# Routing and experts of the second layer: from one after the other to interleaved

### What is the reference?

```python
def _moe2_ref(x, w_gate, w1, w2):              # x (1536, 512), w1 (8, 512, 1024), w2 (8, 1024, 512), fp32
    cap = N // E                               # 192
    logits = x @ w_gate
    order = np.argsort(-logits.flatten())
    for idx in order:                          # greedy, best logit first
        tok, e = idx // E, idx % E
        if assigned[tok] >= 0 or counts[e] >= cap:
            continue
        assigned[tok] = e
        counts[e] += 1
    for e in range(E):
        mask = assigned == e
        h = np.maximum(x[mask] @ w1[e], 0.0)
        out[mask] = h @ w2[e]
    return out
```

### What was edited?

The experts of layer 2 are no longer worked off by number after the routing but in the order in which they close, and their products are written into PE's list at fixed places between the routing's own.

- For each closed expert `k` a list is made alone (`expert_list` on DVE, `ranks` and `token_ids` on PE, `places` on ACT), as `more` steps between the DVE steps of the next phase. The last two lists follow the last phase.
- SP reads the expert's number from memory and loads its whole `w1` and `w2` (2 MB each) to one of three buffers.
- Products are plain fp32 on the weights as loaded, no high and low parts. Both products of an expert have 192 token columns: 8 tiles of 4 and 4 tiles of 8, so 64 in all, and the second gives the rows transposed, which 8 transposes (2 steps of 4) turn back. With 2 steps of 4 for the tokens' transposes an expert has 68 steps of `expert_products`, and 8 experts have 544.
- `fill(n)` writes the next n steps into the list. Phases 2 to 6 take 12, then 1 + 5 in each of three rounds, 1 + 8 in the fourth, and 4: 43 steps each, 215 in all. The two lists after the last phase take 26 each. The other 277 follow.
- ACT has all copies out of PSUM (relu included), in the same order, and the one-hot of places (12 + 4 activations for each list). DVE takes no part in the products.
- The POOL and ACT work on half a first expert's weights in and before phase 0 is gone. The loops over phases and experts are written out.

```diff
+        TILES = 2 * FC + DC
+        FILL_FROM = 2
+        FILL_END = [12, 12, 2]
+        FILL_PICK, FILL_G, FILL_ROUND, FILL_LAST, FILL_FIT = 12, 1, 5, 8, 4
...
-            for e in range(2):
-                for half in range(2):
-                    load_w(E + e, half, half, UNITS + 2 * e + half)
-
+            load_w(E, 0, 0, UNITS)
             sp.wait_ge(s_acc, 3 + UNITS * NC * TC)
             for c in range(NC):
                 sp.dma_start(x1_dram[c * CH:(c + 1) * CH, :].rearrange("(t p) d -> p t d", p=P),
                              acc[:, c * TC:(c + 1) * TC, :]).then_inc(s_x1, 16)
-            with sp.Fori(1, E // 2) as i:
-                for par in range(2):
-                    for half in range(2):
-                        load_w(i * 2 + (E + par), half, half, i * 4 + (UNITS + 2 * par + half))
+            sp.wait_ge(s_lo1, UNITS + 3)
+            sp.wait_ge(s_lo2, UNITS + 3)
+            for k in range(E):
+                sp.wait_ge(s_num, k + 1)
+                number_k = sp.value_load(number_i[0:1, k:k + 1], min_val=1, max_val=E)
+                if k >= 3:
+                    sp.wait_ge(s_tile, (k - 2) * TILES)
+                sp.dma_start(e_w1[k % 3], w1_v[number_k + (E - 1)]).then_inc(s_ew1[k % 3], 16)
+                sp.dma_start(e_w2[k % 3], w2_v[number_k + (E - 1)]).then_inc(s_ew2[k % 3], 16)
...
-            pool.wait_ge(s_hi1, UNITS + 2)
-            for k in range(DC):
-                ins = pool.tensor_tensor(w1lo[:, 1, k], raw1[:, 1, k], w1hi[:, 1, k].bitcast(F32), ALU.subtract)
-            ins.then_inc(s_lo1, 1)
-            split_lo2(1, UNITS + 1)
             pool.wait_ge(s_x1, 16 * NC)
...
+            def gather(k):
+                pool.wait_ge(s_tid, k + 1)
+                if k >= XS:
+                    pool.wait_ge(s_xt2, 2 * (k - XS) + 2)
                 for a in range(2):
+                    pool.indirect_dma_start(out=xs_rows(k, a), out_offset=None, in_=x1_dram,
+                                            in_offset=bass.IndirectOffsetOnAxis(ap=tid[:, 2 * k + a:2 * k + a + 1], axis=0)
+                                            ).then_inc(s_xs[k % XS], 16)
...
+            for k in range(3):
+                gather(k)
+            scatter(0)
+            gather(3)
+            gather(4)
+            scatter(1)
+            gather(5)
+            scatter(2)
+            gather(6)
+            gather(7)
+            for k in range(3, E):
+                scatter(k)
...
-            split_hi(1, 16 * (E + 1), UNITS + 1, (s_y, 8 + UNITS * NC * TC))
...
+            def places(k):
+
+                base = k * (NT + 4)
+                act.wait_ge(s_list, k * KL + LIST_AT["ninp"])
+                for t in range(NT):
+                    act.activation(place_off[:, t], place[:], ACT.Abs, bias=ninp[:, t:t + 1], scale=1.0).then_inc(s_oh2, 1)
+                    yield
+                for m in range(4):
+                    act.wait_ge(s_oh2, base + 3 * m + 3)
+                    act.activation(place_oh[:, 3 * m:3 * m + 3], place_off[:, 3 * m:3 * m + 3], ACT.Relu, bias=one_f[:], scale=-1.0
+                                   ).then_inc(s_oh2, 1)
+                    yield
...
+            for ph in range(1, PHASES):
+                filled = ph >= FILL_FROM
+                fill(FILL_PICK * filled)
+                one_hot = places(ph - 1)
+                for r in range(2):
+                    fill(FILL_G * filled, one_hot)
+                    fill(FILL_ROUND * filled, one_hot)
+                for _ in one_hot:
+                    pass
+                for r in range(2, ROUNDS):
+                    fill(FILL_G * filled)
+                    fill((FILL_ROUND if r < ROUNDS - 1 else FILL_LAST) * filled)
+                fill(FILL_FIT * filled)
+            for k in range(PHASES - 1, E):
+                fill(FILL_END[0])
+                one_hot = places(k)
+                fill(FILL_END[1], one_hot)
+                for _ in one_hot:
+                    pass
+                fill(FILL_END[2])
+            for _ in tiles:
...
+            def expert_list(k, final):
...
+                dve.wait_ge(s_list, at("avail"))
+                V.tensor_reduce(number[:, k:k + 1], avail[:], AX.X, ALU.max).then_inc(s_list, 1)
+                yield
+                dve.wait_ge(s_list, at("number"))
+                V.tensor_copy(number_i[:, k:k + 1], number[:, k:k + 1]).then_inc(s_num, 1)
+                V.tensor_scalar(sel[:], avail[:], number[:, k:k + 1], None, ALU.is_equal).then_inc(s_list, 1)
+                yield
+                V.scalar_tensor_tensor(waiting[:], avail[:], number[:, k:k + 1], waiting[:], ALU.not_equal, ALU.mult
+                                       ).then_inc(s_list, 1)
+                dve.wait_ge(s_list, at("sel"))
+                V.tensor_tensor(col_e[:], asg[:], bc_e(sel[:]), ALU.mult).then_inc(s_list, 1)
+                yield
+                dve.wait_ge(s_list, at("col_e"))
+                with nc.allow_low_precision("zeros and one 1 are summed"):
+                    V.tensor_reduce(col[:], col_e[:], AX.X, ALU.add).then_inc(s_list, 1)
+                yield
+                dve.wait_ge(s_list, at("col"))
+                dve.wait_ge(s_rank, k + 1)
+                V.tensor_tensor(inq[:], PS[:, 3, 16:16 + NT], col[:], ALU.mult).then_inc(s_list, 1)
+                yield
+                dve.wait_ge(s_list, at("inq"))
+                V.tensor_scalar(ina[:], inq[:], float(HALF), None, ALU.is_gt).then_inc(s_list, 1)
+                yield
+                dve.wait_ge(s_list, at("ina"))
+                V.scalar_tensor_tensor(ninp[:], ina[:], float(HALF), inq[:], ALU.mult, ALU.subtract).then_inc(s_list, 1)
+                V.tensor_tensor(ids[:, :, 1], ina[:], tokid[:], ALU.mult).then_inc(s_list, 1)
+                yield
+                dve.wait_ge(s_list, at("idb"))
+                V.tensor_tensor(ids[:, :, 0], tokid[:], ids[:, :, 1].bitcast(F32), ALU.subtract).then_inc(s_list, 1)
+                yield
+                dve.wait_ge(s_ids, k + 1)
+                V.tensor_copy(tid[:, 2 * k:2 * k + 2], PS[0:HALF, 3, 32:34]).then_inc(s_tid, 1)
...
-                pick(T)
+                more = expert_list(ph - 1, False) if ph else iter(())
+                pick(T, more)
...
+                                f"G{r}{part}", T, False, more if r == 0 and part or r == 1 and not part else iter(()))
+                            more if r == 2 else iter(()))
...
+            for k in range(PHASES - 1, E):
+                for _ in expert_list(k, k == E - 1):
+                    pass
...
+            def ranks(k):
+                pe.wait_ge(s_list, k * KL + LIST_AT["col"])
+                T.matmul(PS[:, 3, 16:16 + NT], tri[:], col[:], start=True, stop=False)
+                for t in range(NT - 1):
+                    ins = T.matmul(PS[:, 3, 17 + t:16 + NT], ones[:], col[:, t:t + 1].to_broadcast([P, NT - 1 - t]), start=False,
+                                   stop=t == NT - 2)
+                ins.then_inc(s_rank, 1)
+
+            def token_ids(k):
+                pe.wait_ge(s_list, k * KL + LIST_AT["ida"])
+                pe.wait_ge(s_oh2, (k + 1) * (NT + 4))
+                for t in range(NT):
+                    ins = T.matmul(PS[0:HALF, 3, 32:34], place_oh[:, t, :], ids[:, t], start=t == 0, stop=t == NT - 1)
+                ins.then_inc(s_ids, 1)
...
+                    pe.wait_ge(s_ew1[k % 3], 16 * (k // 3 + 1))
...
+                            if f == 0 and d % 2 == 0:
+                                pe.wait_ge(s_xc, 2 * k + d // 2 + 1)
+                            if d == 0 and n >= 2:
+                                pe.wait_ge(s_tc, n - 1)
+                            ins = T.matmul(PS[:, 5 + n % 2, 0:CAP], e_w1[k % 3][:, d, f * P:(f + 1) * P], xT[k % 2][:, d, :],
+                                           start=d == 0, stop=d == DC - 1)
+                            if d == DC - 1:
+                                ins.then_inc(s_tile, 1)
+                            yield
+                        if f == 1 and k:
+                            for a in range(2):
+                                y_transposed(k - 1, a)
+                                yield
+                    pe.wait_ge(s_ew2[k % 3], 16 * (k // 3 + 1))
...
+                    for d in range(DC):
+                        n = k * TILES + 2 * FC + d
+                        for f in range(2 * FC):
+                            if f == 0:
+                                pe.wait_ge(s_tc, n - 1)
+                            if d == 0 and f == 2 * FC - 1:
+                                pe.wait_ge(s_tc, n)
+                            ins = T.matmul(PS[:, 5 + n % 2, 0:CAP], e_w2[k % 3][:, f, d * P:(d + 1) * P], hT[f],
+                                           start=f == 0, stop=f == 2 * FC - 1)
+                            if f == 2 * FC - 1:
+                                ins.then_inc(s_tile, 1)
+                            yield
```

(46 more changed lines are left out.)

319 lines of the change are left out of this document (142 added, 177 removed).

### Where does the old version spend its time?

One profiled execution on the slowest core, in us unless ns is written; L12 is line 12 of the kernel. 1 busy time (PEld: TensorE's weight loads), 2 busy tenths in 40 slices (PEclk: granted clock), 3 DMA queues, 4 the chain that ended last, 5 costly groups with the idle time before them and its releaser, 6 DMA issues.

```text
span 1565.4 us, 19234 instructions
## 1 busy us (share of the span) xinstructions
PE 1421.9 (91%) x7330; PEld 1176.4 (75%) x7330; DVE 647.8 (41%) x1561; ACT 343.6 (22%) x523; POOL 188.7 (12%) x187
## 2 busy tenths in 40 slices
PE   8898999999999999999999999999997333299997
PEld 5786888888888888888888888888885222288886
DVE  5445723223233232322323333232234888656663
ACT  5554211212111121121211102112122000034441
POOL 4540201101011010110101101011010200011110
PEclk9879999999999999999999999999999555589999
DMA  7562201011010110101101011010110300046660
GB/s 166 128 151 72 81 1 54 0 54 54 0 54 0 54 54 0 54 0 54 54 0 54 0 54 54 0 54 0 54 54 0 134 0 0 10 138 222 198 217 21
DMA packets 80023, 91.76 MB, mean 59 GB/s; under 512 B 36977, under 2 KB 43121, under 8 KB 79985
## 3 DMA queue, kind: packets, MB, share of 16 engines
q1 hardware_dynamic: 77936, 84.98, 17.2%
q0 software_dynamic: 2048, 6.29, 1.3%
HBM read 84.97 MB, written 6.29 MB: 58 GB/s over the span
## 4 chain that ended last, share of the span: by engine, by line
PE 86%; DVE 7%; issue 2%; POOL 1%; DMA 1%; ACT 1%; SPq 1%; DVEq 0%; POOLq 0%; ACTq 0%
PE PS L1302 26%; PE PS L1304 26%; PE PS L1303 26%; PE PS L1370 2%; PE PS L1256 2%; DVE G L1022 1%; PE PS L1237 1%; PE PS L1227 1%; DMA kp<-in_kT 1%; DVE xlo L873 0%; DVE thr L1020 0%; POOL klo L449 0%; DVE lo L1033 0%; PE PS L1393 0%; PE PS L1373 0%
## 5 line engine op out<-in xcount | busy, mean ns | idle before, releaser
L1302 PE MATMUL PS<-xhi,w1hi 128*128 128x512 f32 (+1 forms) x1024 | 371.8, 363 | 1.4 <-DVE xlo L1088 1.3
L1304 PE MATMUL PS<-xhi,w1lo 128*128 128x512 f32 (+1 forms) x1024 | 370.6, 362 | 0.0
L1303 PE MATMUL PS<-xlo,w1hi 128*128 128x512 f32 (+1 forms) x1024 | 370.5, 362 | 0.0
L1302 PE MATMUL PS<-w2hi,hhi 128*128 128x512 f32 (+1 forms) x896 | 349.5, 390 | 0.0
L1304 PE MATMUL PS<-w2hi,hlo 128*128 128x512 f32 (+1 forms) x896 | 349.3, 390 | 0.0
L1303 PE MATMUL PS<-w2lo,hhi 128*128 128x512 f32 (+1 forms) x896 | 349.0, 390 | 0.0
L633 ACT ACTIVATE hhi<-PS 128x512 fp32r<-128x512 f32 (+1 forms) x256 | 135.9, 531 | 906.7 <-PE PS L1304 905.5
L879 DVE SCALAR_TENSOR_TENSOR hlo<-PS,hhi 128x512 fp32r<-128x512 f32 (+1 forms) x256 | 155.4, 608 | 410.5 <-ACT hhi L633 408.7
L895 DVE SCALAR_TENSOR_TENSOR acc<-PS,prob_e,acc 128x512 f32<-128x512 f32 x180 | 135.1, 751 | 333.4 <-PE PS L1304 333.4
L1302 PEld LDWEIGHTS PS<-xhi,w1hi 128*128 128x128 f32 x1024 | 194.7, 190 | 34.7 <-issue 1.6
L1303 PEld LDWEIGHTS PS<-xlo,w1hi 128*128 128x128 f32 x1024 | 194.8, 190 | 30.7
(11 more groups left out here) (201 smaller groups left out, 881.9 us busy)
## 6 DMA issues: line engine op xcount, KB each, us to landing
raw<-in_w SPq DMA_DIRECT2D x64, 1024.0 KB, 5.5
vs<-in_v SPq DMA_DIRECT2D x16, 192.0 KB, 3.1
x_rows<-acc SPq DMA_DIRECT2D x3, 1024.0 KB, 10.3
vw<-in_v SPq DMA_DIRECT2D x16, 120.0 KB, 3.0
qs<-in_qT SPq DMA_DIRECT2D x4, 384.0 KB, 5.9
kp<-in_kT SPq DMA_DIRECT2D x4, 384.0 KB, 6.7
raw<-in_qT SPq DMA_DIRECT2D x4, 384.0 KB, 4.0
raw<-in_kT SPq DMA_DIRECT2D x4, 384.0 KB, 4.9
```

The lines of the kernel that those rows point to most:

```text
L1302: T.matmul(o, whi, xh, start=first, stop=False)
L1303: T.matmul(o, whi, xl, start=False, stop=False)
L1304: return T.matmul(o, wlo, xh, start=False, stop=last)
```

### How long did it take before?

| | us |
|---|---|
| median of 3 runs | 1572.35 (1562.14 to 1572.5) |
| the profiled execution, its own time | 1567.13 |
| its span, first to last instruction | 1565.4 |
| mean granted TensorE clock | 0.935 of full speed |
| PE busy | 1421.9 |
| DVE busy | 647.8 |
| first step of the routing starts | 1212.09 |
| last product of the experts starts | 1557.03 |

### What was predicted before the run?

Bound: the routing by DVE's chain, the experts by PE. Terms -7.6 + 1.5 + 11.5 + 3.5 - 84.4 + 0.5 = -75.0 from the profiled 1567.1 give 1492.1, as a median 1497; range 1472 to 1540.

### Faster or slower?

The edit saved 4.0% of the run time.

Four runs of the changed kernel took 1497.0 to 1507.91 us, median **1505.76**; four of the kernel before on the same chip 1571.03 (1562.14 to 1572.5). The ratio is 0.9597, 95% interval 0.9541 to 0.9652. The medians differ by 65.3 us, where 75 were forecast. The profiled execution took 1507.91 us, with a span of 1506.2.

The account below looks back on a forecast made before the run.

Parts of the forecast that it names:

- Phase 0: First routing phase: without POOL's two splits, which slow DVE's steps, it falls from 27.2 to 19.6 us, -7.6.
- Phase 1: Routing phase with the first list and no steps: id products wait for ACT's activations, +1.5 us, bounds 0.3 and 4.
- The step: Expert products: a plain product of 192 columns costs 0.328 us by columns, 0.335 a step, 22.8 an expert.
- Filled phases: Phases 2 to 6, with 43 steps in PE's pauses: +2.3 us each, +11.5 for five, not under +0.3 a phase.
- The term of the pick: Pick in phases 2 to 6: 12 steps and the ranks overfill a pause of 3.82 us, +1.2 a phase.
- The term that failed was ACT's: PE's wait for ACT's 16 activations: +0.3 us in each of phases 2 to 6, 1.4 at each last list.
- The clock's rise: Start of phase 2: 7 us at half speed before full clock, +3.5 us, bounds 2 and 10.
- The clock did swing: Rival, filled phases: short pauses make the clock go back and forth, +43 us, 1540; chance 7%.
- PE was not late everywhere: Rival, filled phases: PE comes late everywhere, 27 to 30 us a phase instead of 21.9, 1528; chance 14%.
- A clock that stays low: Rival, filled phases: low clock throughout, 39 us a phase, slower, 1599 with slow lists; chance 5%.
- missing weights: Rival, phases: steps wait for rows or weights not yet there, about 1570, no change; chance 5%.
- hidden columns: Rival, expert products: columns hide behind the weight load, 0.111 us a product, about 1425; chance 2%.

Follow-up runs that it names:

- e4: The changed kernel with no expert steps placed in the routing phases, all 544 after the last list; two executions took 1572.54 and 1596.29 us.
- e6: The kernel before, with POOL's two splits beside phase 0 cut to 4 of 512 columns; 1562.49 us beside 1562.13.
- e1: The changed kernel with the 12 id products of a list after the third round's steps instead of the second's; 1490.49 us, ratio 0.9498.
- e5: The changed kernel with both expert products on 96 instead of 192 token columns; 1491.92 us in one run, before 1562.13.
- e8: e2 with 8 steps instead of 12 in each pick, 20 more steps standing after the routing; 1498.7 us, ratio 0.9556.
- e2: e1 with 24 steps instead of 12 between ranks and ids of the two last lists; 1479.07 us, ratio 0.9432.
- e10: e2 with a small unused iota on POOL after its last partition_all_reduce; 1474.4 us over six runs, ratio 0.9403.
- e3: The changed kernel with a list's one-hot made by one DVE instruction instead of 16 ACT activations; 1504.66 us, ratio 0.9555.
- e9: The changed kernel with a small unused iota on POOL after its last partition_all_reduce; 1495.11 us, ratio 0.9568.
- e11: e2 with PE made to wait in phases 2 to 6, after the second round's steps, for the whole third table; 1491.71 us, one run.
- e12: e11 with PE's wait drawn out by the three small DVE steps that follow the third table; 1509.72 us, one run.
- e7: e2 with idle products, results unused, in PE's pauses in phase 1; 1491.17 us, ratio 0.9532.

### Why was the prediction right, and where its terms were off?

**The mechanism was right.** Time came from the place of the steps, not from their kind: e4, without the places, is no faster than before; with them it is 73.6 us less from the routing on (357.1 to 283.5).

**Phase 0** (-7.6): measured -8.0, and e6 gave -7.55 from the kernel before alone.

**Phase 1** (+1.5): +1.7. It was the wait for ACT, as said: in e1 +0.3 is left.

**The step** (0.335): 0.331 for a product, by a wrong reading. I took the two entries of 0.111 in the earlier trace rows for two products. They are the two entries of one (the code has one product with `vs` between two with `vw`), and the rise from 0.222 at 65 columns to 0.331 at 192 is a floor and then the columns, which e5 shows at 96. Scaling 0.111 by 192/65 gave the right figure by chance. The Trainium skill ("FP8 and Floating Point Precision", TensorE Precision Notes) counts four passes; the estimate from that was 0.320, and the trace agrees within 4%. That its two entries a product are two passes each no run shows. An expert of 68 steps takes 22.4 us, where I had 22.8.

**Filled phases** (+2.3 each): +0.9 in phases 3 and 4. The term of the pick was 1.2; e8 says about 0.5. The other terms were to make +1.1; e8's phases of 19.8 leave +0.2. That PE's lateness to the first part of a table is absorbed by its later parts would explain it; no run tests it. The low bound of +0.3 doesn't follow from its sum: PE's own work of 19.4 us is less than the 19.6 of a phase before.

**The term that failed was ACT's.** I gave the 16 activations "+0.3" a phase and 1.4 for each last list. They cost 0.63 to 1.18 us in three of five phases, 1.1 and 2.6 at the lists, and behind each came a fall of the clock, for which the phases had no term. The prediction had named it as a sign of being wrong ("if the clock falls in them"), and had expected a clock of 1.0 to the end: on that point it was wrong. Phases 5 and 6 took +4.9 and +3.6 instead of +2.3; e1 and e2 show what all of it was worth. Part was covered by what I had costed too high: phases 1 to 6 came out at +17.9 where +16.5 was forecast, the stretch after the routing at -80.8 where I had -84.4. That the total came so near is in part luck.

**The clock's rise** (+3.5 in phase 2): e2's phase 2 waits 0.8 us for the first rows and else for nothing, and is 4.2 us longer than its others; in e10 it is 2.9.

**The start** (nothing): +9.0. The step that failed is "the later phases get no POOL arithmetic": I counted that as nothing but a gain, and did not ask what POOL holds at the end of the program. Another 1.7 us ahead of the routing lies within attention's spread: 44 us of low clock there against 34.

**Queues** (nothing): right. In the changed kernel PE has no wait for DMA from phase 1 on; in e2, whose ids come later, one of 0.8 us for the first gather. **Tail** (+0.5): +1.0, a second copy, transposed and scattered, behind the last product.

By the sum, against the profiled spans: -75.0, +1.0 in phases 0 to 6, +3.6 after them, +0.5 in the tail, +10.7 ahead of the routing make -59.2, which is 1565.4 to 1506.2. The medians differ by 65.3, since the profiled run of after was its slowest, 2.2 above its median, and that of before stands 3.9 below its own.

**The rivals.** The clock did swing, at five places of the profiled run, and cost about 9.8 us (the remainder above), not 43. The rule of the Trainium skill ("TensorE: Matmul & The Clock Gate", A second HAM failure mode), that short pauses between groups of matmuls make the clock go back and forth, saw the direction: these five falls did follow short pauses of PE. But by e3, e9, e11 and e12 such a pause is not enough. PE was not late everywhere: 0.9 us a phase. A clock that stays low, missing weights and hidden columns did not happen; the columns are hidden at 96 (e5), not at 192.

### What carries over to other kernels?

Work put into the pauses of another chain pays by its place: fill a pause to slightly over its length, and price first the engine that feeds the filling (here 16 small ACT instructions), because a fall of the clock followed some of the waits there, and these cost more than their length. Here one more round for that engine, and 12 more steps ahead of each last list, were worth 17.9 us. When instructions are taken from an engine, look at what it ran last and at the first 15 us of the span.

### What did the hardware show that I had not expected?

- Plain fp32 products appear as two PE entries each: 0.112 us an entry at 96 columns, 0.166 at 192.
- POOL stands 7.0 us between partition_all_reduce and the next tensor operation or iota (6.95 before, 7.01 in e10). Where nothing of the kind follows the last reduction, the start of an execution is 9.0 us later (10.26 against 1.23). The Trainium skill ("GPSIMD Engine Reference", Instruction dispatch) gives about 6 us for the first call of freshly loaded code; if the gap is that, this trace has somewhat more.
- Phase 1 of e7, with PE busy 15.65 of 21.0 us and 2.00 of 2.00 in places, did not raise the clock; unbroken expert products did, 3.8 (e10) to 6.7 us (e2) after the first step.
- The same stand of 1.17 us at the same place of the same order was followed by a fall of the clock in one execution (phase 5 of the changed kernel, 24.5 us) and by none in another (e9, 21.6 us).
